# A delta-rule attention stage: 32-row triangular inverses taken whole on VectorE

**Profiler page.** How to read it: one execution, slowest core, us unless ns; L and a number is a source line. 1 busy time by engine, 2 the same in 40 slices (tenths; PEclk the granted TensorE clock), 3 DMA queues, 4 the chain that set the end, 5 groups by cost and what they waited for, 6 DMA issues and landing times.

```text
span 612.0 us, 16957 instructions
## 1 busy us (share of the span) xinstructions
PE 506.9 (83%) x7052; PEld 464.1 (76%) x7052; DVE 366.9 (60%) x540; ACT 286.5 (47%) x463; POOL 97.8 (16%) x132
## 2 busy tenths in 40 slices
PE   6728789787979898300899999999998789999897
PEld 5627678676869887200698998999988679999896
DVE  4593356424460110580699999999996257867474
ACT  3303223131313131520699999999896135443434
POOL 4332231030500000085001101111010430000000
PEclk9776665568555575555799999999999889999899
DMA  7743510101000000643656557655210230000202
GB/s 131 132 78 88 214 30 3 26 6 29 4 3 3 4 3 2 207 154 130 231 206 193 181 194 256 231 192 167 78 40 26 78 90 1 1 0 2 78 0 79
DMA packets 60834, 54.66 MB, mean 89 GB/s; under 512 B 41155, under 2 KB 54339, under 8 KB 60774
## 3 DMA queue, kind: packets, MB, share of 16 engines
q1 hardware_dynamic: 55750, 41.37, 22.8%
q0 software_dynamic: 3968, 12.19, 6.0%
q10 hardware_dynamic: 1056, 0.20, 0.2%
HBM read 76.16 MB, written 12.19 MB: 144 GB/s over the span
## 4 chain that ended last, share of the span: by engine, by line
PE 44%; DVE 3%; issue 2%; ACT 2%; DMA 1%; POOL 0%; DVEq 0%; ACTq 0%; POOLq 0%
PE ps L1423 4%; PE ps L1425 4%; PE ps L1424 4%; PE ps L1440 4%; PE ps L1442 4%; PE ps L1441 4%; PE ps L1700 3%; PE ps L1698 3%; PE ps L1699 3%; PE ps L1711 2%; PE ps L1432 2%; PE ps L1713 2%; PE ps L1712 2%; PE ps L1413 1%; PE ps L1686 1%
## 5 line engine op out<-in xcount | busy, mean ns | idle before, releaser
L1381 DVE TENSOR_TENSOR w2l<-raw,w2h 128x768 fp32r<-128x768 f32 x76 | 67.7, 952 | 6.6 <-ACT w2h L1324 6.6
L1381 DVE TENSOR_TENSOR w1l<-raw,w1h 128x1024 fp32r<-128x1024 f32 x54 | 62.9, 1219 | 3.3 <-ACT w1h L1324 1.2
L1324 ACT CAST w2h<-raw 128x768 fp32r<-128x768 f32 x76 | 58.4, 849 | 0.4 <-DMA raw<-in_moe_w_dram 0.2
L1324 ACT CAST w1h<-raw 128x1024 fp32r<-128x1024 f32 x54 | 53.5, 1066 | 0.8 <-DMA raw<-in_moe_w_dram 0.7
L1440 PE MATMUL ps<-w2h,hh 128*128 128x384 f32 x152 | 52.3, 344 | 1.8 <-DVE hl L1386 1.8
L1442 PE MATMUL ps<-w2h,hl 128*128 128x384 f32 x152 | 50.9, 335 | 0.0
L1441 PE MATMUL ps<-w2l,hh 128*128 128x384 f32 x152 | 50.8, 334 | 0.0
L1423 PE MATMUL ps<-w1h,xh 128*128 128x512 f32 x114 | 47.4, 416 | 1.6 <-DVE xl L1373 1.6
L1425 PE MATMUL ps<-w1h,xl 128*128 128x512 f32 x114 | 45.5, 399 | 0.0
L1424 PE MATMUL ps<-w1l,xh 128*128 128x512 f32 x114 | 45.2, 396 | 0.0
L1561 ACT ACTIVATE h<-ps 128x384 f32<-128x384 f32 x32 | 15.6, 491 | 54.5 <-PE ps L1700 54.5
(11 more groups left out here) (215 smaller groups left out, 1190.7 us busy)
## 6 DMA issues: line engine op xcount, KB each, us to landing
raw<-in_moe_w_dram SPq DMA_DIRECT2D x57, 512.0 KB
raw<-in_moe_w_dram SPq DMA_DIRECT2D x76, 384.0 KB
x_sorted<-zeros SPq DMA_DIRECT2D x1, 3648.0 KB, 13.3
x_all<-x_sorted POOLq DMA_DIRECT2D x19, 192.0 KB, 2.9
y_sorted<-x_all POOLq DMA_DIRECT2D x19, 192.0 KB, 2.2
q_nat<-in_q_dram SPq DMA_DIRECT2D x24, 96.0 KB, 3.1
v_nat<-in_v_dram SPq DMA_DIRECT2D x24, 96.0 KB, 2.9
out_dram<-res SPq DMA_DIRECT2D x12, 192.0 KB, 2.0
```

Of the source, the lines that this page charges most:

```text
L1324: act.copy(hi(par), raw).then_inc(s_wh, 1)
L1381: dve.tensor_tensor(lo(par), raw, hi(par).bitcast(F32), ALU.subtract).then_inc(s_wl, 1)
```

**Starting point.**

| what | before |
|---|---|
| time, median of 3 runs | 615.26 us (609.35 to 618.71) |
| the profiled execution's own time / its span | 613.57 us / 612.0 us |
| first vector step of the recurrence (r_sb, L617) starts | 64.32 us |
| first pass of substitution, the transposes back behind it | 29.71 to 42.54 us, 42.57 to 46.20 us |
| the last r_sb starts | 233.37 us |
| attention's last copy (lg, L451), the router stage's first load | 245.12 us, 245.55 us |
| TensorE busy, 60 to 240 us (12 windows of 15 us) | 154.3 of 180 us |
| VectorE busy, the same windows | 63.1 of 180 us |
| granted TensorE clock, 15 to 45 us / 45 to 90 us / 90 to 120 us | 0.77 / 0.61 / 0.50 of full |
| 120 to 150 us / 150 to 210 us | 0.73 to 0.82 / 0.50 to 0.52 |

**Computes.**

```python
# B, H, S, D = 2, 8, 768, 48; all float32
k_n = k / (norm(k, axis=-1) + 1e-6)
for t in range(S):
    y[:, :, t] = einsum('bhd,bhde->bhe', q[:, :, t], state)
    v_old      = einsum('bhde,bhd->bhe', state, k_n[:, :, t])
    state      = state + beta[t] * einsum('bhd,bhe->bhde', k_n[:, :, t], v[:, :, t] - v_old)
# y, as B x S x 384, goes through
#   a routed layer of 8 experts (384 -> 1024 -> 384, one expert for each token), then
#   h = relu(x @ w_in); out = (h * sigmoid(conv3(h))) @ w_out
```

**Change tried.** VectorE substitutes the 32-row blocks whole: 62 instructions for a pass (a copy, a memset of the diagonal, then a product and a sum for each of 30 columns) instead of 29, on j x (31 - j) elements for column j instead of 2 x j x (15 - j). z16, merged16, the copies around them and GpSimd's masking of off-diagonal blocks are gone; z32 and o12 take the transposed inverses straight from the transposes. In the prologue the keys of four steps are turned, multiplied and masked first; the queries' products are written by TensorE meanwhile and masked after the first pass. The products of 4 and 5 come before the recurrence as well. GpSimd's second half of the weights and values waits until the first pass is over. Step 0 reads no state (it is zero). The cut of the later passes over the steps is set by SUB_R and SUB_S.

```diff
-    SB = 16
     NBLK = P // BLK
-    NM, NK, NQ, NKB, NV = 4, 3, 2, 3, 3
+    NM, NKQ, NK, NQ, NKB, NV, NW = 4, 5, 3, 2, 3, 3, 3
     GR = 2
     UR = GR * U
     assert UR == BLK
-    NSUB = 1 + 2 * (SB - 2)
+    NSUB = 2 + 2 * (BLK - 2)
     NLOAD = B * GS
-    EARLY = 6
+    EARLY = 8
...
             load(sp, k, k_nat, s_lk, 0, 0, (0,))
+            load_k(1)
             load_q(0)
-            load_k(1)
             load_q(1)
...
-            def off_blocks(g):
-                pool.wait_ge(s_at, g // GR + 1)
-                m = Mf[:, g // GR % 2, g % GR * U:(g % GR + 1) * U]
-                pool.tensor_tensor(m, m, off[:].unsqueeze(1).to_broadcast([P, U, BLK]), ALU.mult).then_inc(s_off, 1)
             weights(0)
+            weighted_keys(0)
             weights(1)
-            weighted_keys(0)
+            weighted_keys(1)
+            pool.wait_ge(s_sub, NSUB)
             weighted_values(0)
-            off_blocks(0)
-            off_blocks(1)
-            weighted_keys(1)
+            weights(2)
+            weights(3)
             weighted_values(1)
-            weights(2)
             weighted_keys(2)
-            weights(3)
+            weights(4)
             weighted_values(2)
-            off_blocks(2)
-            off_blocks(3)
+            weights(5)
...
+            def diagonal_blocks(g):
+                d = Dm[:, g % GR * U:(g % GR + 1) * U]
+                act.wait_ge(s_dt, 2 * (g // GR + 1))
                 if g >= 2:
                     act.wait_ge(s_wp, GS * (g - 1))
-                act.copy(X64[:, g % 2, :, 1, :], blocks(6)).then_inc(s_x1, 1)
-                act.wait_ge(s_xtp, g + 1)
-                act.copy(XT[:], blocks(5)).then_inc(s_xtc, 1)
-            def x_first(g):
-                act.activation(X64[:, g % 2, :, 0, :], blocks(6), ACT.Copy, scale=first[:, 0:1]).then_inc(s_x0, 1)
+                act.copy(X64[:, g % 2, :, 1, :], d)
+                act.activation(X64[:, g % 2, :, 0, :], d, ACT.Copy, scale=first[:, 0:1]).then_inc(s_x0, 1)
...
+            def mask_k(n):
                 g, st = divmod(n, GS)
+                us = slice(st * H, (st + 1) * H)
                 dve.wait_ge(s_gr, n + 1)
-                if st == 0:
-                    dve.wait_ge(s_wt, g + 1)
-                    if g >= NM:
-                        dve.wait_ge(s_z32, g - NM + 1)
-                        dve.wait_ge(s_op, GS * (g - NM + 1))
+                dve.wait_ge(s_wt, g + 1)
+                if g >= NM:
+                    dve.wait_ge(s_z32, g - NM + 1)
+                dve.tensor_tensor(heads(M[:, g % NM, us]), grams(n, 0), heads(weight[:, g % NW, us]),
+                                  ALU.mult).then_inc(s_gM, 1)
...
-                x, a = diagonal(x_blk), diagonal(a_blk)
+                x, a = square(x_blk), square(a_blk)
                 for op in range(subs_done[0], subs_done[0] + count):
                     p, i = divmod(op, NSUB)
                     if i == 0:
                         dve.wait_ge(s_at, p + 1)
-                        dve.wait_ge(s_cst, NCST)
                         if p:
                             dve.wait_ge(s_dt, 2 * p)
-                        dve.tensor_tensor(x, a, eye16[:].unsqueeze(1).to_broadcast([P, 2, SB, SB]),
-                                          ALU.add).then_inc(s_sub, 1)
+                        dve.tensor_copy(x, a).then_inc(s_sub, 1)
                         continue
-                    j, ni = (i + 1) // 2, SB - 1 - (i + 1) // 2
                     dve.wait_ge(s_sub, op)
-                    if i % 2:
-                        dve.tensor_tensor(upd[:, :, 0:j, 0:ni],
-                                          a[:, :, j, j + 1:SB].unsqueeze(2).to_broadcast([P, 2, j, ni]),
-                                          x[:, :, 0:j, j:j + 1].to_broadcast([P, 2, j, ni]),
-                                          ALU.mult).then_inc(s_sub, 1)
+                    if i == 1:
+                        ones = x_blk[:].rearrange("p (s w) -> p s w", w=BLK + 1)[:, :, 0:1]
+                        dve.memset(ones, 1.0).then_inc(s_sub, 1)
+                        continue
+                    j, ni = i // 2, BLK - 1 - i // 2
+                    u = upd[:, 0:j * ni].rearrange("p (j n) -> p j n", n=ni)
+                    if i % 2 == 0:
+                        dve.tensor_tensor(u, a[:, j:j + 1, j + 1:BLK].to_broadcast([P, j, ni]),
+                                          x[:, 0:j, j:j + 1].to_broadcast([P, j, ni]), ALU.mult).then_inc(s_sub, 1)
                     else:
-                        dve.tensor_tensor(x[:, :, 0:j, j + 1:SB], x[:, :, 0:j, j + 1:SB], upd[:, :, 0:j, 0:ni],
-                                          ALU.add).then_inc(s_sub, 1)
+                        dve.tensor_tensor(x[:, 0:j, j + 1:BLK], x[:, 0:j, j + 1:BLK], u, ALU.add).then_inc(s_sub, 1)
                 subs_done[0] += count
...
-            mask(0)
-            mask(1)
+            mask_k(0)
+            mask_k(1)
             fold(0)
-            mask(2)
-            mask(3)
+            mask_k(2)
+            mask_k(3)
             fold(1)
             to_units(0)
             substitute(NSUB)
             from_units(0)
             norms_a(2)
             norms_b(2)
-            one_plus(0)
-            mask(4)
-            mask(5)
-            fold(2)
+            mask_q(0)
+            mask_q(3)
+            r_step(0)
+            mask_q(2)
+            mask_q(1)
             norms_a(3)
             norms_b(3)
-            AFTER_R = {2: 9, 6: 9}
-            AFTER_S = {1: 10, 2: 10, 5: 10, 6: 10}
+            mask_k(4)
+            mask_q(4)
+            mask_k(5)
+            mask_q(5)
+            fold(2)
+            SUB_R = {1: 4, 2: 14, 3: 16, 5: 13, 6: 13}
+            SUB_S = {1: 14, 2: 14, 4: 12, 5: 12, 6: 12}
             for n in range(NSTEP):
-                g, st = divmod(n, GS)
-                late = EARLY + n
-                r_step(n)
-                if st == 1 and g + 1 < NG:
-                    one_plus(g + 1)
-                if n in (0, 3):
-                    norms_a(4 + n // 3)
-                    norms_b(4 + n // 3)
-                if late < NSTEP:
-                    mask(late)
-                    if late % GS == 1:
-                        fold(late // GS)
-                    if late % (GS * GR) == GS * GR - 1:
-                        to_units(late // (GS * GR))
-                substitute(AFTER_R.get(n, 0))
+                late = EARLY + n - 1
+                if n:
+                    r_step(n)
+                    if n == 1:
+                        mask_k(EARLY - 1)
+                        mask_q(EARLY - 1)
+                        fold(3)
+                    if late < NSTEP:
+                        mask_k(late)
+                        mask_q(late)
+                        if late % GS == 1:
+                            fold(late // GS)
+                    if n == 1:
+                        to_units(1)
+                    if late == NSTEP - 1:
+                        to_units(2)
+                    substitute(SUB_R.get(n, 0))
+                    if n == 3:
+                        from_units(1)
+                    if n == 7:
+                        from_units(2)
                 s_step(n)
-                substitute(AFTER_S.get(n, 0))
-                if n in (2, 6):
-                    from_units((n + 2) // 4)
+                if n == 0:
+                    mask_k(EARLY - 2)
+                    mask_q(EARLY - 2)
+                if n < 2:
+                    norms_a(4 + n)
+                    norms_b(4 + n)
+                substitute(SUB_S.get(n, 0))
...
+            def z32(g):
+                pe.wait_ge(s_dt, 2 * (g // GR) + 1)
                 for u in range(U):
                     for b in range(B):
-                        i = 2 * b
-                        o = pe.matmul(blocks(5)[quad[i], u], Dm[quad[i], g % GR * U + u], IZ[quad[i], u],
-                                      start=True, stop=True)
-                o.then_inc(s_xtp, 1)
-            def z32(g):
-                pe.wait_ge(s_xtc, g + 1)
-                pe.wait_ge(s_x0, g + 1)
+                        o = pe.matmul(blocks(bank_z(g))[quad[2 * b + 1], u], M[quad[2 * b], g % NM, u, BLK:STEP],
+                                      DT[quad[2 * b], g % GR * U + u], start=True, stop=True)
+                o.then_inc(s_z32, 1)
...
+            for n in range(FIRST):
+                if n >= 2:
+                    pe.wait_ge(s_kc, n - 1)
+                turn_k(n)
+            pe.wait_ge(s_bc, 1)
+            for n in range(FIRST):
+                if n == 2:
+                    pe.wait_ge(s_warm, 2)
+                if n == 3:
+                    pe.wait_ge(s_gM, 1)
+                products(n, 0, 1, 0).then_inc(s_gr, 1)
+            for n in range(FIRST):
+                if n < 2:
+                    pe.wait_ge(s_kc, n + 3)
+                else:
+                    pe.wait_ge(s_qc, n - 1)
+                turn_q(n)
```

(227 more changed lines are left out.)

153 lines of the change are left out of this document (63 added, 90 removed).

**Forecast.** The prediction took a chain of loads, key products, substitution and merges to bound the prologue, and TensorE's program order from 64 us on. It summed 615 - 13 (prologue) - 26 (recurrence) = 576 and predicted 577 us, range 562 to 594.

**After the run.** Run time went down by 6.9%.

The changed kernel takes 570.29 us (median of 4 runs, 569.14 to 572.25) against 614.88 us for the kernel before beside it: ratio 0.9306, 95% interval 0.9236 to 0.9375, faster. In a second comparison it took 570.70 us (6 runs, 566.29 to 578.04) against 615.43 us: again 0.9306 (0.9214 to 0.9397). Medians and ranges are over all executions, ratios and their intervals over those outside a slower state (an execution over 1.5% above the fastest of the same kernel counts as slow), so gains taken from the two can differ by up to 5 us.

What follows compares the result with a forecast made beforehand.

Steps and rivals of the forecast that it cites:

- The first pass starts near 20.5 us, takes 23 us, r_sb starts near 51 us: Prologue: keys first start the substitution near 20.5 instead of 29.71 us; r_sb starts near 51 instead of 64.3.
- 27 us of merges leave the recurrence: Recurrence: three removed TensorE groups hold 11.3, 11.1 and 10.1 us, five sixths behind 64 us: 27 us saved.
- 4 us for waits around the merges: Recurrence: waits around the removed merge groups add perhaps 4 us to the saving.
- 2 us for the missing state reads of step 0: Recurrence, step 0: the missing state reads save about 2 us.
- 7 us of VectorE's longer passes stick out: Recurrence: two VectorE passes of 23 us for 13, two transposes ahead in steps 3 and 7; 7 us charged.
- Net 26 us in the recurrence: Recurrence: savings from merges, waits and state reads, less the charge for longer passes, come to 26 us net.
- The stages behind: After attention: these stages were forecast to be untouched by the change.
- Keys first save time in the chain: Prologue: with keys first the substitution should start near 20.5 us instead of 29.71.
- the 13 us up to r_sb: Prologue: r_sb starts near 51 us instead of 64.3, saving 13 us.
- The way to the other side: Recurrence: low clock, both later passes stick out 20 us or more, GpSimd slows them; near 617 us; slower by over 2%: 0.02.

**Why the prediction was right, and which of its terms were off.**

**The main cause of the 44.6 us (614.88 to 570.29 us) is the merge of 16-row blocks that left TensorE.** The kernel before with nothing but that merge and its copies taken out (its inverses then lack those parts) took 570.11 us against 615.43 us, 45.3 us less (by the ratio to before, 0.9343, 40 us); the changed kernel beside it took 570.70 us, ratio 0.9306. So leaving the merge out is worth as much as the whole change, within 5 us. And the changed kernel with 800 matmuls of the same size, whose results nobody reads, back in TensorE's recurrence took 602.93 us, ratio 0.975 instead of 0.9306, about 27 us of the gain. Neither trial holds TensorE's granted clock fixed, so both measure the merge together with what it does to waits and clock. Before, the three groups were busy for 32.5 us in all (11.3, 11.1, 10.1 us), on an engine busy for 154 of 180 us there; the kernel gives TensorE its instructions in one order, and what follows a merge group starts behind it.

**The rest of the change came out even in the whole time, within some 2 us (570.70 against 570.11 us).** Up to the start of the recurrence its parts are visible: the first pass starts 9.45 us earlier and is 10.1 us longer, so the keys' head start pays for the 32-row pass there, and the recurrence starts 13.3 us earlier because only 7.9 us stand behind the pass instead of 21.8 us. In the recurrence the longer passes cost time: the kernel before without the merge has 93.1 us from r_sb of step 0 to r_sb of step 8 in its profiled execution (r_sb is VectorE's first operation of a step), the changed kernel 120.3 and 117.0 us in two. The steps behind it took 32.3 us there, at a granted clock of 0.50, against 19.9 and 23.2 us. That the two whole times come out equal therefore rests in part on the clock; whether it would again is not shown.

Point by point:

- *The first pass starts near 20.5 us, takes 23 us, r_sb starts near 51 us.* Measured 20.26, 22.9 and 51.00 us. Sizing the pass from two instructions of the old one (0.2 us each and 1 ns for an element) held up to 240 elements, where one took 0.41 us.
- *27 us of merges leave the recurrence.* Right in kind and nearly in size: putting the matmuls back cost 27 us by the ratios and 32.6 us by the medians. The 4 us for waits around the merges and the 2 us for the missing state reads of step 0, which the sum added to it, were not measured by themselves.
- *7 us of VectorE's longer passes stick out.* Too low. TensorE waited 19.6 us for r_sb (13.3 us in a second execution) where it had waited 2.9 us, and up to step 4 the recurrence took 75.1 us (71.6 us) against 73.1 us before though 11.5 us of merges had left those steps. With the middle columns of the two later passes left out (results incomplete), r_sb of step 8 came 12.2 us earlier than in the one execution and 8.5 us earlier than in the other. The waiting is not all due to the longer pass: the kernel before without the merge, with its 16-row passes, waited 11.5 us for r_sb. And much of it was the order: VectorE stood 8.27 us for ScalarE's squares with 14 ready instructions behind that wait in its order, and three of these then took 4.64 us under GpSimd's work, for some 0.75 us at the length that the same sizes have in the first pass (0.25, 0.24 and 0.27 us). With the norms moved behind these instructions the kernel took 564.79 us, ratio 0.9135 instead of 0.9306, and the waits for r_sb were 9.4 us.
- *Net 26 us in the recurrence.* Measured 33.7 us (from r_sb 0 to the router's first load 181.2 us before, 147.5 us after). The term that the sum lacked is the clock. From r_sb of step 8 to r_sb of step 11 the profile has 34.6 us before and 19.9 us after; the merges there explain 5.8 us, the other 9 us go with a granted clock of 0.50 to 0.68 before, and after it of 0.67 up to 178 us and 1.00 from there. The same 32 records of the matmul behind r_sb took 1.95 us in step 8, at the lower clock, and 1.14 us in step 9, at the higher one. Behind step 11 it is 12.2 against 7.3 us. That is about 14 us in this execution. It hid the low charge for VectorE, so the two errors of the recurrence cancelled in part, and that is luck. In another execution of the changed kernel the recurrence gained 31.7 us, steps 8 to 11 took 23.2 us and the end 9.3 us, which leaves about 8.5 us for the clock; the share varies from run to run, and why the clock rises in one and not in another was not settled. The stages behind, which the sum leaves untouched, were 2.7 and 2.0 us longer in the two executions.
- *Keys first save time in the chain.* They do so at the start of the recurrence, not shown at the end. With loads and queries put back in line the pass started 9.5 us and r_sb 8.3 us later, but attention ended only 2.7 us later (1.0 us against the second execution) and the kernel took 572.69 us, ratio 0.930 against 0.9306. What closed the gap is seen in part (2.4 us in step 7 with the clock at 0.78 against 0.50), and how much of the head start survives on average stays open within the spread between runs (566.29 to 572.25 us for the changed kernel, one at 578.04 us aside). So the 9.45 us that the sum takes from the earlier start of the pass are not shown in the whole time, though the 13 us up to r_sb were.
- *The way to the other side, both later passes sticking out by 20 us each,* did not come: all of the waits for r_sb together were 19.6 us, and 13.3 us in the second execution.

**GpSimd beside VectorE.** Before, the first instructions of the first pass took 1.14 to 1.42 us while GpSimd masked and weighted; the same sizes took 0.21 us later in the pass. After, with GpSimd held back until the pass is over, none in the first pass did; in step 1, where it is not held back, an instruction of 84 elements took 1.82 us against 0.25 us, and it ends 0.1 us after GpSimd's. The Trainium skill, "Trainium Architecture — The Big Picture", section "What this means for kernel authors", says that the port pair that VectorE and GpSimd share is an exclusive lock and not a split of bandwidth; the trace agrees. What holding GpSimd back is worth by itself was not run; nor were the dropped warming-up matmuls or the step without state.

**What to carry to other kernels.**

Where one engine is busy for six sevenths of a stretch and runs in program order, count what leaves it first: here VectorE took on 31.7 us of busy time and the kernel still followed what left TensorE (53.9 us, of which 32.5 us were merges). When the work moves to an engine with slack, look in its order for what stands ahead of the moved work and waits for a third engine; moving one small group gave about 5 us (564.79 beside 570.29 and 570.70 us). And judge a stretch of small matmuls by its granted clock before explaining a difference of some microseconds in it: compare steps with equal work at equal clock, and in more than one execution.

**What the runs showed of the hardware.**

TensorE's granted clock does not follow from its busy share in a stretch. In the kernel with short later passes it was busy for 8.00 of 8.00 and 13.00 of 13.00 us (steps 8 and 9) at a granted clock of 0.50 (1.2 GHz), and in the kernel before for 10.50 of 14.00 us (167 to 181 us), also at 0.50; in the changed kernel step 9 ran at 1.00 (2.4 GHz) with 7.68 of 8.00 us busy, and in the kernel before without the merge 106 to 114 us did with 6.40 of 8.00 us. The Trainium skill, "TensorE: Matmul & The Clock Gate", section "Part 1: The HAM clock gate (the "warmup" mystery)", says that the clock follows how busy the engine has been. By the busy time of these rows the traces do not bear it out, and the measurement decides.

On VectorE a chain of dependent small instructions has a floor: in the first pass after the change one took 0.19 us for 30 elements and 0.41 us for 240, with about 0.03 us between them.
